# Stores of Y issued by ScalarE, row masks in fp16 tile by tile, and the second slot's weights held back

### Which function is being tuned?

```python
# attention: B,H,S,D = 4,8,768,48
for t in range(S):
    kt, vt, bt = k_n[:, :, t], v[:, :, t], beta[:, :, t, None]
    y[:, :, t] = einsum('bhd,bhde->bhe', q[:, :, t], state)
    v_old = einsum('bhde,bhd->bhe', state, kt)
    state = state + bt[..., None] * einsum('bhd,bhe->bhde', kt, vt - v_old)
x = y.transpose(0, 2, 1, 3).reshape(3072, 384)
# top-1 experts: E = 8, w1 (8,384,1024), w2 (8,1024,384)
logits = x @ w_gate; e = argmax(logits, axis=1)
x = gate_w[:, None] * (relu(x @ w1[e]) @ w2[e])      # row by row
# dense: w_in (384,2048), w_out (2048,384)
h = x @ w_in
out = (h * sigmoid(h)) @ w_out
```

### What was edited?

- Each chunk's Y is stored to memory by DMAs on ScalarE's queue, behind the copy of the state, and no longer on the sync engine's.
- Each load of a slot's weights is cut in four DMAs. The second slot's first loads wait until the gathers of the rows of slots 0 and 1 have landed.
- The one-hot of experts, and copies of the constants `upper`, `ones` and `iota`, are in fp16; the two count products read these.
- A row's slot number is found by rounding (adding and taking away 1.5 * 2^23) in place of a comparison with all slots and a sum.
- The row masks are made tile by tile, in 24 operations behind the slot masks, and each product of masks waits only for its own tile.
- The end of the gate's logits on TensorE is written out in place of a loop, in the same order.

```diff
+ROUND = 1.5 * 2.0 ** 23
...
-            onehot = sbm("onehot", [P, NT, E])
+            onehot = sbm("onehot", [P, NT, E], F16)
...
-            def store_y(c):                       # sync engine
-                sp.wait_ge(y_out, c + 1)
-                for j in range(HQ):
-                    sp.dma_start(x_v[j, c * C:(c + 1) * C], Y_sb[rows(j), c % 2]).then_inc(x_store[c % 2], 16)
...
-                if c:
-                    store_y(c - 1)
                 for i in low_pieces(c):
                     store_parts(i)
-            store_y(NC - 1)
...
-                sp.dma_start(W16[:, j % NW, layer].rearrange("p s m -> p (s m)").unsqueeze(1),
-                             w16_e[:, bass.ds(expert, 1), layer, :], **how).then_inc(w_load[layer][j % NW], 16)
+                dst = W16[:, j % NW, layer].rearrange("p s m -> p (s m)").unsqueeze(1)
+                for s_ in range(NS):
+                    at = slice(s_ * 2 * HW // NS, (s_ + 1) * 2 * HW // NS)
+                    sp.dma_start(dst[:, :, at], w16_e[:, bass.ds(expert, 1), layer, at], **how).then_inc(w_load[layer][j % NW], 16)
...
             for j in range(NW):
+                if j:
+                    sp.wait_ge(xs_load[0], 16)
+                    sp.wait_ge(xs_load[1], 16)
                 load_weights(j, 0)
                 load_weights(j, 1)
...
-            for k_ in range(NT - 2, NT):
-                logits(k_ - 1)
-                turn_rows(k_)
+            logits(NT - 3)
+            turn_rows(NT - 2)
+            logits(NT - 2)
+            turn_rows(NT - 1)
             logits(NT - 1)
...
-            pe.matmul(bank[0][:, 0:NT * E], upper[:], flat, start=True, stop=True).then_inc(rt_pe, 1)
-            pe.matmul(bank[1][:, 0:NT * E], ones[:], flat, start=True, stop=True).then_inc(rt_pe, 1)
+            pe.wait_ge(halved, 2)
+            pe.matmul(bank[0][:, 0:NT * E], upper16[:], flat, start=True, stop=True).then_inc(rt_pe, 1)
+            pe.matmul(bank[1][:, 0:NT * E], ones16[:], flat, start=True, stop=True).then_inc(rt_pe, 1)
             pe.wait_ge(rt_dve, 33)
             for i in range(NT):
+                pe.wait_ge(in_row_ready, i + 1)
                 m = pe.matmul(bank[2][:, 0:2 * SLOTS], in_row[:, i], ids[:, i].rearrange("p w j -> p (w j)"), start=i == 0, stop=i == NT - 1)
...
+            def store_y(c):                       # ScalarE
+                act.wait_ge(y_out, c + 1)
+                for j in range(HQ):
+                    act.dma_start(x_v[j, c * C:(c + 1) * C], Y_sb[rows(j), c % 2]).then_inc(x_store[c % 2], 16)
...
                 if c + 1 < NC:
                     copy_s(c)
+                if c:
+                    store_y(c - 1)
...
             take_y(NC - 1)
+            store_y(NC - 1)
...
-            dve.tensor_scalar(at_row[:], pos[:], 1.0 / P, None, ALU.mult).then_inc(rt_dve, 1)
+            dve.tensor_scalar(at_row[:], pos[:], 1.0 / P, -(P - 1) / (2 * P), ALU.mult, ALU.add).then_inc(rt_dve, 1)
             dve.wait_ge(rt_dve, 24)
-            dve.tensor_tensor(in_slot[:], wide(at_row[:], IS, 2), wide(jota, IS, 1), ALU.is_ge).then_inc(rt_dve, 1)
+            dve.tensor_scalar(at_slot[:], at_row[:], ROUND, None, ALU.add).then_inc(rt_dve, 1)
             dve.wait_ge(rt_dve, 25)
-            dve.tensor_reduce(at_slot[:], in_slot[:], AX_X, ALU.add).then_inc(rt_dve, 1)
-            dve.wait_ge(rt_dve, 26)
-            dve.tensor_scalar(at_slot[:], at_slot[:], -1.0, None, ALU.add).then_inc(rt_dve, 1)
+            dve.tensor_scalar(at_slot[:], at_slot[:], -ROUND, None, ALU.add).then_inc(rt_dve, 2)
...
-            dve.tensor_tensor(in_row[:], wide(at_row[:], [P, NT, P], 2), wide(iota[:], [P, NT, P], 1), ALU.is_equal).then_inc(rt_dve, 1)
...
             dve.tensor_scalar(ids[:, :, 1], in_slot[:], index[:], None, ALU.mult).then_inc(rt_dve, 2)
+            for i in range(NT):
+                dve.tensor_scalar(in_row[:, i], iota16[:], at_row[:, i:i + 1], None, ALU.is_equal).then_inc(in_row_ready, 1)
...
+            pool.tensor_copy(ones16[:], ones[:]).then_inc(halved, 1)
+            pool.tensor_copy(upper16[:], upper[:]).then_inc(halved, 1)
```

More of the change, by code:

```diff
@@ L73, in build @@
         iota = sb("iota", [P, P])
+        iota16 = sb("iota16", [P, P], F16)
+        ones16 = sb("ones16", [P, P], F16)
+        upper16 = sb("upper16", [P, P], F16)
         index = sb("index", [P, 1])
@@ L176, in build @@
         rt_dve, rt_pool, rt_pe = sem("rt_dve"), sem("rt_pool"), sem("rt_pe")
+        in_row_ready = sem("in_row_ready")
         exp_done = sem("exp_done")
+        halved = sem("halved")
         l_copied, slots_ready = sem("l_copied"), sem("slots_ready")
@@ L478, in _ @@
                 pe.wait_ge(xs_lo, j + 1)
-                pe.wait_ge(w_load[0][j % NW], 16 * (j // NW + 1))
+                pe.wait_ge(w_load[0][j % NW], 16 * NS * (j // NW + 1))
                 for h in range(2):
@@ L491, in _ @@
                 b = bank[6 + j % 2]
-                pe.wait_ge(w_load[1][j % NW], 16 * (j // NW + 1))
+                pe.wait_ge(w_load[1][j % NW], 16 * NS * (j // NW + 1))
                 if j >= 2:
@@ L819, in _ @@
             dve.tensor_copy(index[:], bank[7][:, 0:1]).then_inc(iota_cp, 1)
-            dve.wait_ge(iota_cp, 2)
+            dve.tensor_copy(iota16[:], iota[:]).then_inc(iota_cp, 1)
+            dve.wait_ge(iota_cp, 3)
             dve.memset(s_bank[:], 0.0).then_inc(s_zero, 1)
@@ L942, in _ @@
             dve.wait_ge(rt_dve, 28)
-            dve.tensor_tensor(in_row[:], wide(at_row[:], [P, NT, P], 2), wide(iota[:], [P, NT, P], 1), ALU.is_equal).then_inc(rt_dve, 1)
-            dve.tensor_tensor(in_slot[:], wide(at_slot[:], IS, 2), wide(jota, IS, 1), ALU.is_equal).then_inc(rt_dve, 1)
+            dve.tensor_tensor(in_slot[:], wide(at_slot[:], IS, 2), wide(jota, IS, 1), ALU.is_equal).then_inc(rt_dve, 2)
             dve.wait_ge(rt_dve, 30)
```

### What did one profiled run look like?

How to read it: one execution, slowest core, us unless ns; L and a number is a source line. 1 busy time by engine, 2 the same in 40 slices (tenths; PEclk the granted TensorE clock), 3 DMA queues, 4 the chain that set the end, 5 groups by cost and what they waited for, 6 DMA issues and landing times.

```text
span 1088.7 us, 32682 instructions
## 1 busy us (share of the span) xinstructions
PE 908.6 (83%) x14557; PEld 648.7 (60%) x14557; DVE 490.2 (45%) x999; ACT 318.6 (29%) x560; POOL 61.7 (6%) x76
## 2 busy tenths in 40 slices
PE   4277788667686527999999999699999999999998
PEld 4266677666576426777777777444555546455564
DVE  3996677677783161222222222266344261523400
ACT  1213232323233201332332322255233251523300
POOL 1000000000000001111111110410010100000000
PEclk9955555657655657999999999899999999999999
DMA  9668888776758653785786670310010100000000
GB/s 248 164 182 221 232 212 242 203 208 193 223 168 245 190 208 126 295 302 208 302 305 238 257 278 23 95 36 1 16 44 8 51 1 23 8 15 15 8 23 30
DMA packets 107980, 159.13 MB, mean 146 GB/s; under 512 B 35440, under 2 KB 94832, under 8 KB 103360
## 3 DMA queue, kind: packets, MB, share of 16 engines
q1 hardware_dynamic: 98848, 133.84, 39.2%
q0 software_dynamic: 3520, 10.82, 3.6%
q10 hardware_dynamic: 5472, 12.39, 3.1%
HBM read 163.49 MB, written 40.70 MB: 188 GB/s over the span
## 4 chain that ended last, share of the span: by engine, by line
PE 66%; DVE 10%; DMA 8%; SPq 7%; issue 6%; ACT 2%; POOL 0%; ACTq 0%; DVEq 0%
PE bank L530 17%; PE s_bank L545 11%; PE s_bank L499 10%; PE bank L488 7%; PE bank L545 6%; DMA W<-w_parts 3%; DMA x_homes<-x_rows 3%; SPq L270 3%; PE bank L369 2%; SPq L263 2%; PE bank L357 2%; DVE prod L784 2%; DVE T_inst L787 2%; PE bank L406 2%; PE bank L402 2%
## 5 line engine op out<-in xcount | busy, mean ns | idle before, releaser
L530 PE MATMUL bank<-xT,WI 128*128 128x512 f16 x864 | 189.8, 381 | 1.1 <-DVE xT L990 1.1
L530 PEld LDWEIGHTS bank<-xT,WI 128*128 128x128 f16 x864 | 83.8, 98 | 104.8 <-DVE g L999 4.6
L499 PE MATMUL s_bank<-W,hT 128*128 128x384 f16 x744 | 126.0, 326 | 11.8 <-DVE hT L973 9.4
L488 PE MATMUL bank<-xsT,W 128*128 128x128 f16 x2232 | 131.9, 221 | 1.8 <-issue 1.2
L488 PEld LDWEIGHTS bank<-xsT,W 128*128 128x128 f16 x2232 | 129.2, 99 | 3.2 <-issue 1.9
L545 PE MATMUL s_bank<-WO,gT 128*128 128x384 f16 x768 | 126.9, 326 | 0.0
L499 PEld LDWEIGHTS s_bank<-W,hT 128*128 128x128 f16 x744 | 71.1, 98 | 57.6 <-issue 10.7
L545 PEld LDWEIGHTS s_bank<-WO,gT 128*128 128x128 f16 x768 | 75.2, 98 | 49.0
L1001 DVE TENSOR_TENSOR gT<-g,gT 128x512 f16<-128x512 f32 x96 | 66.4, 692 | 65.7 <-ACT gT L702 65.7
L702 ACT CAST gT<-g 128x512 f16<-128x512 f32 x96 | 59.3, 618 | 83.3 <-DVE g L999 83.3
L999 DVE TENSOR_TENSOR g<-bank,sig 128x512 f32<-128x512 f32 x96 | 65.6, 683 | 32.6 <-ACT sig L698 32.6
(11 more groups left out here) (132 smaller groups left out, 864.9 us busy)
## 6 DMA issues: line engine op xcount, KB each, us to landing
W<-w_parts SPq DMA_DIRECT2D x62, 1536.0 KB
stage<-in_w SPq DMA_DIRECT2D x128, 192.0 KB, 3.5
w_parts<-parts SPq DMA_DIRECT2D x128, 192.0 KB, 2.9
KQ<-in_kq SPq DMA_DIRECT2D x48, 192.0 KB, 6.0
KV<-in_kv SPq DMA_DIRECT2D x24, 384.0 KB, 6.3
y_sorted<-ys ACTq DMA_DIRECT2D x31, 192.0 KB, 4.0
x_rows<-Y_sb SPq DMA_DIRECT2D x96, 48.0 KB, 2.9
x_homes<-x_rows SPq DMA_DIRECT2D x24, 192.0 KB, 4.4
```

The source lines that it names most:

```text
L488: m = pe.matmul(b[:, f_ * P:(f_ + 1) * P], w1h(j % NW, pw)[:, kd, fi * P:(fi + 1) * P], xsT[:, j % 2, px, kd * P:(kd + 1) * P], start=(kd ...
L499: m = pe.matmul(b[:, 0:DM], hT[:, j % 2, ph, fi * P:(fi + 1) * P], w2h(j % NW, pw)[:, fi, :], start=(fi == 0 and t == 0), stop=(fi == KF - ...
L530: m = pe.matmul(bank[2 + t % 3][:], wi(pw)[:, kd, fi * P:(fi + 1) * P], xT[:, n % 2, px, kd], start=(kd == 0 and i == 0), stop=(kd == KD - ...
```

### How fast was the old version?

| | us |
|---|---|
| time, median of 3 runs | 1088.68 (1083.81 to 1088.82) |
| profiled execution's own time | 1090.45 |
| span of its profile | 1088.7 |
| TensorE busy | 908.6 (83%) |
| VectorE busy | 490.2 (45%) |
| ScalarE busy | 318.6 (29%) |
| start of the count products of routing | 390.06 |
| start of the first slot's gather | 407.54 |
| start of the first slot's products | 416.82 |

### What did the forecast say?

The prediction took the sync engine's queue late in attention, then serial routing, as bounding the time where the change acts. Savings of 10 us (attention) and 7.6 (routing and gather) from 1088.7 gave 1071 us, range 1059 to 1081.

### What happened to the run time?

Change in run time: -1.1%.

| | before | after |
|---|---|---|
| median, us (6 runs each) | 1086.78 (1083.81 to 1088.82) | 1073.36 (1070.49 to 1078.48) |
| profiled execution's own time, us | 1090.45 | 1072.64 |
| span of its profile, us | 1088.7 | 1070.9 |

The ratio of the times is 0.9891 (95% interval 0.987 to 0.9911), 13.4 us less by the medians. Timed a second time, beside other runs of the kernel before, the changed kernel stood at 0.9866 (0.9835 to 0.9898) of the kernel before, 14.7 us less. The two profiled executions differ by more, 17.8 us.

A forecast was written before the change was run, and what follows sets the result against it.

The forecast's parts named there:

- the two places: Where the change acts: late attention, led by the sync engine's queue, 10 us; then the serial routing stretch with gather, 7.6 us.
- the attention term: Attention and its tail: moving stores of Y to ScalarE's queue lets row loads start earlier; 10 us saved.
- The row masks: Routing: masks costing 3.36 us at once become 24 fp16 operations, estimated at 2.3 us; 1.0 us saved.
- The product over the masks: Routing: the products, 1.43 us, go under the row masks except the last; 1.3 us saved.
- The slot numbers by rounding: Routing: comparison over slots and its reduction, 0.94 us each, give way to two tiny operations; 1.7 us saved.
- The gather: After routing: 7.10 us falls to 4.6, as the second slot's weight loads no longer compete; 2.5 us saved.
- its rival: First gather: cut loads or first-slot loads nearly through make it short; without hold under 4.5 us, time within 1 us.
- The two count products: Routing: in fp16 they fall from 1.01 + 0.65 us to about half a us; 1.1 us saved.
- Routing and gather together: Serial stretch after attention: count products, slot numbers, masks, mask products and gather save 7.6 us together.
- The strongest way to slower: Attention: ScalarE's four issues per chunk delay its copies, second-slot weights arrive late; loss of 14, about 1095 us; slower 0.04.
- four-way weight loads under the slots: Under the slots: splitting weight loads adds issues to a queue with slack there; no saving or cost counted.

### Why was the prediction right, and which terms were mis-sized?

The prediction was 1071 us, 17.6 less than 1088.7. Measured were 13.4 us less (1073.36 us) in the first measurement and 14.7 in the second. The direction and the two places were right; the sum was 3 to 4 us too large.

**Main cause: issue time on the sync engine's queue.** The prediction said that moving the stores of Y to ScalarE takes their issues out of a queue that leads, so that row tiles come earlier. That is what happened, and it is about half of the gain; the other half is routing and the first gather, 6.0 to 6.6 us by the traces. With these stores alone put back on the sync engine, the kernel stood at 0.9945 of before, against 0.9891 and 0.9866 with the whole change: the move is worth 5.8 to 8.5 us, each figure uncertain by 3 to 4 us as their intervals go. It was the issues and hardly the waiting. A sync engine that waited for each Y at the old places but issued nothing left the kernel at 0.9907 (0.9872 to 0.9942), level with the first measurement of the change and with an interval that overlaps both that of the second (0.9835 to 0.9898) and that of the kernel with the stores back (0.9922 to 0.9968); so the times alone do not rule out a small part for the waiting. Four idle small stores per chunk at those places, which nothing waited for, cost 10.2 us beside the changed kernel, with intervals well apart. Each such issue holds the queue 0.61 us, 2.4 us a chunk, ahead of the piece stores and row loads. TensorE's matmuls waited 28.3 us for row tiles before, 9.9 and 10.7 us in two traces of the changed kernel and 12.9 with only the wait put back, and 18.8 and 18.4 with the stores or the idle issues back. The loads' own time from issue to landing hardly moved, 4.4 us in the median before and 4.5 and 4.0 in the two traces of the changed kernel, so the tiles came earlier mainly because they were asked for earlier. What is not parted from the issue time is what the idle stores' transfers cost the DMA engines. The Trainium skill ("DMA: Bandwidth & Descriptors", Issuing engines are not separate DMA queues) states that starting DMAs from several engines saves only the issuing sequencer's time, as all run on the same 16 DMA engines. The traces agree: on ScalarE's queue a store of Y took 3.6 us to land in the median, against 2.9 us before, so it did not travel faster.

**The size of the attention term, 10 us, was too large.** The prediction took 6.0 us from one window and a part of 21.0 us of waits (28.3 with the last one, which its window cut off). The profiled pair seemed to confirm it with 9.9 us, but two executions of the changed kernel differ by 8 us there. By the times the move brought 5.8 to 8.5 us. Steady in all traces are 5.3 us at the end of attention, where the queue has no gap. Of the rest, part may be paid back elsewhere: ScalarE now loses 46.6 us ahead of its weight conversions to issuing. What that costs on the path was not isolated. A hint, from different chips: the kernel with idle issues and Y's stores on ScalarE stood at 0.9975, the one with the stores on the sync engine instead at 0.9945, some 3 us apart. The extra transfers of the idle stores may be in that as well.

**The row masks were mis-sized: 2.3 us forecast for 24 operations, 3.98 measured.** The forecast named no row for its 2.3 us. The 24 are slower than the one operation over all rows that they replace, 3.36 us. One begins every 0.16 us, and with an fp32 source every 0.19, so only 32 ns hang on the type. Most of an operation's length is there for a shorter one too: one over 24 elements took 0.18 us, one over 128 took 0.25. On VectorE's modes the Trainium skill ("VectorE: DVE Perf Modes", The perf-mode tier table (the rule you actually need)) gives `tensor_scalar` 4 times the basic rate for bf16 and 2 times for fp32; taking fp16 as bf16 and one element a cycle at the 0.96 GHz of its Specifications, that is an estimate of 33 and 67 ns for 128 elements, and the difference fits the 32 ns measured. By the same estimate some 0.13 us of the 0.16 are what each operation costs anyway. The product over the masks runs under them except its last 0.3 us and saves 1.1 us, less the 0.6 us that the masks grew. The slot numbers by rounding saved 1.6 us, for 1.7 forecast. So from the first operation on the slot numbers to the gather 2.1 us were saved, where 1.7 + 1.0 + 1.3 = 4.0 were forecast.

**The gather was under-sized, 2.5 us forecast, 2.9 to 3.5 measured.** It took 7.1 us before and 3.6 in the first trace of the changed kernel, 3.7 to 4.2 in the others with the hold. The prediction's mechanism holds: without the hold on the second slot's weights, row numbers to the end of the first products took 15.7 us in one trace, with it 12.0 and, in five other traces, 11.4 to 13.1, and 16.2 before. That tells the hold from its rival, the loads cut in four, by the traces; the times (0.9911 without the hold) cannot show it. The two count products fell from 1.66 to about 0.5 us, as forecast, but VectorE's gate operations beside them now end later than they do, and 0.9 us were saved for 1.1 forecast. With the 0.1 us between, routing comes to 3.1 us, and the stretch from the end of the logits to the gather, 20.0 us before, is 16.9 in every trace of a kernel with all of the changed routing. Routing and gather together are 6.0 to 6.6 us, for 7.6.

**What did not happen.** The strongest way to slower was that ScalarE's issues would delay its copies on TensorE's chain, to 1095 us. They do take ScalarE's time, but it mostly waited for TensorE at the copies of U and of the state (118.1 and 71.3 us between 40 and 380 us before). TensorE's waits for these two copies did not grow: 5.3 and 1.8 us before, 4.0 and 1.8 after. Of the four-way weight loads under the slots nothing is to be seen: behind the first products the kernel before takes 665.5 us and the changed one 664.8 and 667.5.

### What carries over to other kernels?

A queue that only issues transfers can be the bottleneck: read its timeline for stretches without a gap, and count issues, not bytes. Moving a few small stores to an engine that mostly waits pays where such a gap is missing, here at the end of attention, and not their whole issue time: 96 issues of 0.61 us are 59 us, and the gain was 5.8 to 8.5. Before cutting one wide VectorE operation into tiles to overlap it, multiply what a short operation costs by the number of tiles: with 24 tiles of 128 elements the masks grew by 0.6 us, over half of the 1.1 that the overlap gave.

### What was not expected of the hardware?

- An issue of 32 x 8 pieces holds the sync engine's queue 0.61 us in the median, alike for pieces of 192 and of 64 bytes.
- A VectorE operation over 128 fp16 elements per partition begins every 0.16 us here, and every 0.19 us from an fp32 source.
- Attention's length varies from one execution of the same kernel to the next (377.6 and 369.5 us to the end of the logits), more than what lies behind the first slot's first products (664.8 and 667.5 us in the same two traces).
